# Tokens transposed by quarters of the model dimension, seven swapped slots, and the expert slices moved on GpSimd's queue

**Profiler page.** The page is one execution under the profiler, slowest core; times in us unless marked ns, Lnnn a source line. Parts: engine busy times, 40 slices in busy tenths (PEclk is TensorE's granted clock), DMA queues, the critical chain, the costliest instruction groups (busy, mean ns, idle before and its releaser), DMA issues.

```text
span 1101.0 us, 19053 instructions
## 1 busy us (share of the span) xinstructions
PE 1086.3 (99%) x7865; PEld 889.1 (81%) x7865; DVE 481.5 (44%) x939; ACT 312.0 (28%) x669; POOL 8.4 (1%) x20
## 2 busy tenths in 40 slices
PE   8999999899999999999999999999999999999998
PEld 8999964577688888888888888888888888888886
DVE  6898852235553433334334333442343324433332
ACT  5566531222122333223212222222132212222210
POOL 1000000000000000000000000000000000000000
PEclk9999999999999999999999999999999999999999
DMA  7676349948531010011001100110011001000111
GB/s 258 225 267 228 112 159 359 384 165 249 158 96 39 20 49 10 1 29 39 11 1 29 49 1 3 34 43 1 1 39 39 1 1 40 18 1 32 45 48 48
DMA packets 39957, 91.65 MB, mean 83 GB/s; under 512 B 5184, under 2 KB 5440, under 8 KB 39872
## 3 DMA queue, kind: packets, MB, share of 16 engines
q1 hardware_dynamic: 39872, 90.42, 24.7%
HBM read 82.02 MB, written 4.72 MB: 79 GB/s over the span
## 4 chain that ended last, share of the span: by engine, by line
PE 96%; DMA 2%; ACT 1%; DVE 1%; issue 0%; SPq 0%; POOL 0%; POOLq 0%; ACTq 0%
PE ps L1111 24%; PE ps L1110 24%; PE ps L1109 24%; PE pj L1091 6%; PE pj L795 4%; PE ps L826 4%; PE ps L857 3%; PE ps L972 1%; PE ps L1044 1%; DMA wslot<-in_moe_w_dram 1%; PE ps L810 1%; PE ps L1004 1%; PE pj L910 1%; DMA w1late<-in_moe_w_dram 1%; PE pj L780 1%; PE ps L780 1%
## 5 line engine op out<-in xcount | busy, mean ns | idle before, releaser
L1111 PE MATMUL ps<-w2hl,hsp 128*128 128x512 f32 x1152 | 452.1, 392 | 0.0
L1110 PE MATMUL ps<-w2hl,hsp 128*128 128x512 f32 x1152 | 450.6, 391 | 0.0
L1109 PE MATMUL ps<-w2hl,hsp 128*128 128x512 f32 x1152 | 449.2, 390 | 0.1
L715 DVE SCALAR_TENSOR_TENSOR hsp<-pj,hsp 128x384 fp32r<-128x384 f32 x382 | 191.0, 552 | 523.1 <-ACT hsp L465 523.1
L465 ACT ACTIVATE hsp<-pj 128x384 fp32r<-128x384 f32 x382 | 162.3, 492 | 650.5 <-PE pj L1091 650.5
L1111 PEld LDWEIGHTS ps<-w2hl,hsp 128*128 128x128 f32 x1152 | 216.2, 188 | 45.9
L1109 PEld LDWEIGHTS ps<-w2hl,hsp 128*128 128x128 f32 x1152 | 216.4, 188 | 43.6 <-issue 1.3
L1110 PEld LDWEIGHTS ps<-w2hl,hsp 128*128 128x128 f32 x1152 | 216.2, 188 | 42.0
L723 DVE SCALAR_TENSOR_TENSOR acc<-ps,p_cur,acc 128x512 f32<-128x512 f32 x126 | 93.6, 743 | 12.8 <-PE ps L1111 12.8
L1091 PE MATMUL pj<-ct,a_cur 128*128 128x384 f32 x288 | 68.2, 338 | 0.0
L1091 PEld LDWEIGHTS pj<-ct,a_cur 128*128 128x128 f32 x288 | 53.2, 187 | 9.4
(11 more groups left out here) (153 smaller groups left out, 512.0 us busy)
## 6 DMA issues: line engine op xcount, KB each, us to landing
wslot<-in_moe_w_dram SPq DMA_DIRECT2D x68, 512.0 KB, 7.0
w1late<-in_moe_w_dram SPq DMA_DIRECT2D x56, 256.0 KB, 5.4
w2raw<-in_moe_w_dram SPq DMA_DIRECT2D x56, 256.0 KB, 2.6
vb<-in_v_dram SPq DMA_DIRECT2D x8, 650.0 KB, 4.0
qT<-in_q_dram SPq DMA_DIRECT2D x8, 576.0 KB, 3.8
out_dram<-acc SPq DMA_DIRECT2D x16, 256.0 KB, 2.0
kT<-in_k_dram SPq DMA_DIRECT2D x7, 576.0 KB, 6.1
a_all<-ast SPq DMA_DIRECT2D x28, 128.0 KB, 2.3
```

The source lines that it names most:

```text
L715: V.scalar_tensor_tensor(out=hsp[par][:, 1, ft, :], in0=hidden_bank(n, ft)[:, :CH], scalar=0.0, in1=hsp[par][:, 0, ft, :].bitcast(FP32), o ...
L1109: M(ps[4 + tt][:, :], hi, w[:, 0, ft, :], start=(ft == 0), stop=False)
L1110: M(ps[4 + tt][:, :], hi, w[:, 1, ft, :], start=False, stop=False)
L1111: ins = M(ps[4 + tt][:, :], lo, w[:, 0, ft, :], start=False, stop=(ft == FT - 1))
```

**Starting point.**

- three runs: 1101.11, 1101.81, 1103.79 us, median 1101.81
- profiled execution: 1102.92 us, span 1101.0 us
- TensorE busy: 1086.3 us, 99% of the span
- VectorE, ScalarE, GpSimd busy: 481.5, 312.0, 8.4 us
- granted TensorE clock: 1.0 over the whole span
- read and written in HBM: 82.02 MB and 4.72 MB
- chain that ended last: PE 96%, DMA 2%, ACT 1%, DVE 1%

**Computes.**

```python
q_p, k_p = phi(q), phi(k)                       # phi: project to 128, subtract max|.|, exp of + and -
num = einsum('bhsf,bhfd->bhsd', q_p, einsum('bhsf,bhsd->bhfd', k_p, v))
x = num / (einsum('bhsf,bhf->bhs', q_p, k_p.sum(2))[..., None] + 1e-6)   # then [2304, 512]

logits = x @ phi                                # first mixture, [2304, 32]
d = exp(logits - logits.max(0)); d /= d.sum(0) + 1e-9
slot_input = d.T @ x                            # [32, 512], 4 slots for each expert
slot_out[e] = maximum(slot_input[e] @ w1[e], 0) @ w2[e]
c = exp(logits - logits.max(1)); c /= c.sum(1) + 1e-9
x = c @ slot_out

P = exp(x @ w_gate - max)                       # second mixture
for _ in range(8):
    P /= P.sum(1) + 1e-9; P /= P.sum(0) + 1e-9; P *= N / E
out = sum over e of P[:, e] * (maximum(x @ w1[e], 0) @ w2[e])
```

**Patch.** The tokens are transposed by quarters of the model dimension (`x_transpose(q)`: quarter `q // 5`, group of tiles `q % 5`), into two small tensors in place of one large one, so that the space of `xT` is free for slots. Four of these transposes are put between the last unit's attention matmuls, and logits are summed quarter by quarter. The routing exponentials are taken straight from PSUM with a maximum per row; a scale per group of rows is applied to the summed result. Slots that held `xT` are loaded as soon as the attention's `kp` and `qp` are read for the last time. Seven chunks (39 to 45) go to new slots in the space of the tokens, three after the second block of the slot-input matmuls and four after the last. The `keep_warm` calls between the last groups of w2 are dropped, `w2first` gets a space of its own, both w2 are laid out on the host with 4 KB contiguous for each partition, and `move_a` is issued by GpSimd. The gate's maximum and the normalization start one step later.

```diff
-LATE_FROM = 2
+LATE_STEPS = [2, 4, 6, 8]
-SINK_AT = 3
+SINK_AT = 4
-W2_AT = 22
+W2_AT = BASE_SLOTS + 4
+SLOT_ORDER = (list(range(LATE, BASE_SLOTS)) + [1] + list(range(BASE_SLOTS + QP_SLOTS, BELOW)) + list(range(BASE_SLOTS, BASE_SLOTS + QP_SLOTS))
+              + [0, BELOW, BELOW + 1])
+SWAPPED = 7
+SWAPPED_EARLY = 3
+XT_COPIES = "DDDAAADADADADADADADA"
...
 def slot_of(n):
...
+    if NSLOT <= n < NSLOT + SWAPPED:
+        return n, 1
     return SLOT_ORDER[n % NSLOT], n // NSLOT + 1
...
-    xT = at("xT", [P, KT, N], XT0)
+    xT = [at("xT_even", [P, N], C1 + 16032), at("xT_odd", [P, N], C1)]
...
         def load_chunk(eng, n):
             s, _ = slot_of(n)
-            if n >= NSLOT:
+            if NSLOT <= s < NSLOT + SWAPPED_EARLY:
+                eng.wait_ge(spart_half, 1)
+            elif s >= NSLOT:
+                eng.wait_ge(spart_ready, 1)
+            elif n >= NSLOT:
                 eng.wait_ge(chunk_used, SLOT_ORDER.index(s) + 1)
...
             sp.wait_ge(pj_ready, 2 * NG * U)
-            for n in range(EARLY, BASE_SLOTS - LATE_EARLY):
+            load_chunk(sp, EARLY)
+
+            sp.wait_ge(kv_ready, 2 * U)
+            for n in range(EARLY + 1, BELOW - QP_SLOTS - 1):
                 load_chunk(sp, n)
-            sp.wait_ge(divided, NI * U)
-            for n in range(BASE_SLOTS - LATE_EARLY, BEFORE_LATE):
-                if n == BASE_SLOTS + 2:
-                    sp.wait_ge(lgp_ready, 2)
+            sp.wait_ge(num_ready, NI * U)
+            for n in range(BELOW - QP_SLOTS - 1, BELOW - 1):
+                load_chunk(sp, n)
+
+            sp.wait_ge(lgp_ready, 2)
+            for n in range(BELOW - 1, BEFORE_LATE):
                 load_chunk(sp, n)
...
-                if p >= 2:
-                    done = LATE_PASSES[1 if p == 2 else 3][1]
-                    sp.wait_ge(a_hi, 6 if p == 2 else 8)
-                    sp.wait_ge(a_lo, 6 if p == 2 else 8)
-                    for g, e in enumerate(done):
-                        move_a(sp, g, e)
...
+            for p in (1, 3):
+                pool.wait_ge(a_hi, 5 + p)
+                pool.wait_ge(a_lo, 5 + p)
+                for g, e in enumerate(LATE_PASSES[p][1]):
+                    move_a(pool, g, e)
...
+            act.wait_ge(cmax_found, 1)
+            A(ex_l[:, :S // 2], ps[4][:, :S // 2], ACT.Exp, bias=sm[:, 1:2], accum_out=sm[:, 2:3]).then_inc(d_exp, 1)
+            A(ex_l[:, S // 2:S], ps[5][:, :S // 2], ACT.Exp, bias=sm[:, 1:2], accum_out=sm[:, 3:4])
+            A(ex_l[:, S:S + LEFT], ps[5][:, S // 2 - LEFT:S // 2], ACT.Exp, bias=sm[:, 1:2]).then_inc(d_exp, 1)
...
+            def x_transpose(q):
+                kt, i = q // 5, q % 5
...
+                for n, T in enumerate(range(BT * i, min(BT * i + BT, NT))):
+                    ins = TR(ps[q % 4][:, P * n:P * n + P], x_sb[:, T, P * kt:P * kt + P], ident[:, :])
+                ins.then_inc(xt_ready, 1)
...
+            x_transpose(0)
+            t_shifted(U - 1, 1)
+            kv(U - 1, 1, 1)
+            x_transpose(1)
+            t_shifted(U - 1, 2)
+            x_transpose(2)
+            numer(U - 1, 0)
+            x_transpose(3)
+            for i in range(1, NI):
+                numer(U - 1, i)
...
+            for q in range(4, 10):
+                x_transpose(q)
+            for kt in range(KT):
+                logits(kt)
+                if kt + 2 < KT:
+                    for q in range(5 * kt + 10, 5 * kt + 15):
+                        x_transpose(q)
...
                     if hf == 1 and fc > 0:
                         pe.wait_ge(ct_act, 1)
-                        keep_warm((0, 8, 26, 34)[fc], ps[2])
...
-                            gate_maximum(step)
+                            gate_maximum(step - 1)
...
+    for name in ("moe_w2", "moe2_w2"):
+        laid[name] = laid[name].reshape(E, FT // 2, 2, P, D).transpose(0, 1, 3, 2, 4).reshape(E, FT // 2, P, 2 * D)
```

More of the change, by code:

```diff
@@ L52 @@
 LATE = 2
-LATE_EARLY = 0
-XT_SLOTS = 9
+FEATURE_SLOTS = 9
+QP_SLOTS = 5
 CHUNKS = 4 * E
-W2_AT = 22
+W2_AT = BASE_SLOTS + 4
 LATE_AT = 8
-BELOW = BASE_SLOTS + XT_SLOTS
-SLOT_ORDER = (list(range(LATE, BASE_SLOTS)) + list(range(LATE_EARLY, LATE)) + list(range(LATE_EARLY)) + [BELOW, BELOW + 1]
-              + list(range(BASE_SLOTS, BELOW)))
+BELOW = BASE_SLOTS + FEATURE_SLOTS
+SLOT_ORDER = (list(range(LATE, BASE_SLOTS)) + [1] + list(range(BASE_SLOTS + QP_SLOTS, BELOW)) + list(range(BASE_SLOTS, BASE_SLOTS + QP_SLOTS))
+              + [0, BELOW, BELOW + 1])
 NSLOT = len(SLOT_ORDER)
+SWAPPED = 7
+SWAPPED_EARLY = 3
+SWAPPED_AT = [0, 2, 4, 1, 3, 5, 6]
+XT_COPIES = "DDDAAADADADADADADADA"
 BEFORE_LATE = 2 * CHUNKS + KT
@@ L67, in late_count, with late_pass, copies_of_xt @@
     return sum(KT * len(es) for _, es in LATE_PASSES[:p]) + kt * len(LATE_PASSES[p][1])
+def late_pass(step):
+    for p, at in enumerate(LATE_STEPS):
+        if at <= step < at + 2:
+            return p, step - at
+    return None, 0
+def copies_of_xt(q, engine):
+    return XT_COPIES[:q + 1].count(engine)
 def slot_of(n):
@@ L123, in build @@
     wslot = [at(f"wslot{i}", [P, F], SL0 + SLOT * i if i < BASE_SLOTS else XT0 + SLOT * (i - BASE_SLOTS) if i < BELOW
-                else SL0 - SLOT if i == BELOW else C3 - N * 4 - 2 * D * 4)
-             for i in range(NSLOT)]
+                else SL0 - SLOT if i == BELOW else C3 - N * 4 - 2 * D * 4 if i < NSLOT else X0 + 2 * SLOT + SLOT * SWAPPED_AT[i - NSLOT])
+             for i in range(NSLOT + SWAPPED)]
+    hs1, hT0, hT1 = [at(name, shape, SL0 + SLOT * SLOT_ORDER[i])
+                     for i, (name, shape) in enumerate((("hs1", [P, F]), ("hT0", [P, FT, P]), ("hT1", [P, FT, P])))]
@@ L159, in build @@
         q_loaded, k_loaded, v_loaded = sem("q_loaded"), sem("k_loaded"), sem("v_loaded")
-        slot_loaded = [sem(f"slot_loaded{i}") for i in range(NSLOT)]
+        slot_loaded = [sem(f"slot_loaded{i}") for i in range(NSLOT + SWAPPED)]
         pj_ready = sem("pj_ready")
@@ L219, in hidden_bank, with xt_psum, xt_view @@
             return ps[ft % HB]
[L221 to L232, removed]
+        def xt_psum(q):
+            if q % 5 < B:
+                return ps[q % 4][:, :]
+            return ps[q % 4][:, :B * LEFT].rearrange("p (b s) -> p b s", b=B)
+        def xt_view(q):
+            kt, i = q // 5, q % 5
+            if i < B:
+                return xT[kt % 2][:, S * i:S * i + BT * P]
+            return xT[kt % 2][:, :].rearrange("p (b s) -> p b s", b=B)[:, :, BT * P:]
         def st_view(hf):
@@ L409, in _ @@
                     q_features(u, 0, 1)
[L412 to L416, removed]
+            for q, engine in enumerate(XT_COPIES):
+                if engine == "A":
+                    act.wait_ge(xt_ready, q + 1)
+                    A(xt_view(q), xt_psum(q), ACT.Copy).then_inc(xt_act, 1)
+            act.wait_ge(cmax_found, 1)
+            A(ex_l[:, :S // 2], ps[4][:, :S // 2], ACT.Exp, bias=sm[:, 1:2], accum_out=sm[:, 2:3]).then_inc(d_exp, 1)
+            A(ex_l[:, S // 2:S], ps[5][:, :S // 2], ACT.Exp, bias=sm[:, 1:2], accum_out=sm[:, 3:4])
+            A(ex_l[:, S:S + LEFT], ps[5][:, S // 2 - LEFT:S // 2], ACT.Exp, bias=sm[:, 1:2]).then_inc(d_exp, 1)
+            A(lg[:, :S // 2], ps[4][:, :S // 2], ACT.Copy)
             A(lg[:, S // 2:S], ps[5][:, :S // 2], ACT.Copy)
             A(lg[:, S:S + LEFT], ps[5][:, S // 2 - LEFT:S // 2], ACT.Copy).then_inc(lg_act, 1)
-            act.wait_ge(d_shift, 1)
-            A(d_tok[:, :, :], d_tok[:, :, :], ACT.Exp).then_inc(d_exp, 1)
+            act.wait_ge(cmax_spread, 1)
             act.wait_ge(cmax_stored, 1)
-            A(ex_l[:, :], lg[:, :S], ACT.Exp, bias=sm[:, 1:2], accum_out=sm[:, 2:3]).then_inc(d_exp, 1)
+            A(sm[:, 24:25], ps[1][:, 0:1], ACT.Exp, bias=sm[:, 0:1]).then_inc(group_scaled, 1)
+            act.wait_ge(spart_ready, 1)
+            act.wait_ge(dsum_inverted, 1)
+            A(spart[:, :], ps[2][:, :], ACT.Copy, scale=sm[:, 27:28]).then_inc(spart_stored, 1)
             act.wait_ge(ltok_shift, 1)
             A(c_tok[:, :, :], l_tok[:, :, :], ACT.Exp).then_inc(c_exp, 1)
-            act.wait_ge(spart_ready, 1)
-            act.wait_ge(dsum_inverted, 1)
-            A(spart[:, :], ps[2][:, :], ACT.Copy, scale=sm[:, 3:4]).then_inc(spart_stored, 1)
             for hf in range(2):
@@ L478, in pair @@
                             A(p_tok[:, :, :].rearrange("p t e -> p (t e)"), ps[3][:, :NT * E], ACT.Exp, bias=sm[:, 5:6]).then_inc(p_exp, 1)
-                        p = (step - LATE_FROM - 1) // 2
-                        if first and j < NC and 2 * p + 1 == step - LATE_FROM and p in range(len(LATE_PASSES)):
+                        p, part = late_pass(step)
+                        if first and j < NC and part == 1:
                             if p == 2:
@@ L563, in divide, with x_transposed @@
                 ins.then_inc(divided, 1)
+            def x_transposed(q):
+                dve.wait_ge(xt_ready, q + 1)
```

(180 more changed lines are left out.)

46 lines of the change are left out of this document (20 added, 26 removed).

**Estimate beforehand.** TensorE's dense pass fills most of the span; before it, the first mixture's end waits for a full, late-started weight queue. Savings of 8.8, 2, 1.2 and 1.5 sum to 13.5 us, less 1.5 kept back: 1090 us, range 1085 to 1096.

**Outcome.** Faster: a run takes 0.51% less time than it did.

Four runs of the changed kernel gave 1096.03 to 1097.57 us, median 1096.67, beside 1102.17 us for the kernel before on the same chip. The ratio is 0.9949 with a 95% interval of 0.9932 to 0.9967: 5.5 us faster, less than half of the 12 us that were forecast. The profiled execution took 1097.57 us with a span of 1095.0 us and a mean granted clock of 0.996.

The account below looks back on a forecast made before the run.

Parts of the forecast that it names:

- The stretch ahead of the second mixture: Up to the second mixture's first slice at 211.47 us: weight waits shrink, saving 8.8 us, plus about 2 and some 1.2.
- nine earlier chunks and seven swapped ones: Weight queue: nine chunks while attention ends, seven before the first is used; last w2 chunk lands at about 193 us.
- the logits' last matmul: End of attention: token transposes that fill idle places there give some 1.2 us.
- routing: Between the logits' copy and the slot-input matmuls: exponentials straight from PSUM shorten 4.9 us by about 2 us.
- the stretch from the second half of w2 on: From 189.73 to 211.47 us: only TensorE's own work remains, 12.9 us in place of 21.7, 8.8 us saved.
- the one on the late passes: Last late pass: loads no longer queue behind the slices' moves; up to 2.0 us of idle matmuls, counted as 1.5.
- the 1.5 us that the forecast kept back for new waits: No place named: 1.5 us held back from the 13.5 us sum for new waits on copies.
- the strongest way to the other side: Without identity transposes, clock halves over some 20 us of matmuls, adding 20 us, about 1110; no own chance, slower overall 0.04.
- weaker rival: Third late pass waits because GpSimd issues sixteen moves too slowly; they have about 20 us; no own chance, slower overall 0.04.

**Why the prediction was wrong.**

The prediction forecast 1090 us and the kernel took 1096.67. The main cause of what was measured: weights that land earlier bring the second mixture's start forward by 11.4 us, and the slices' moves on GpSimd's queue cost about 5.9 us later. With these moves alone the kernel before took 1107.20 in place of 1101.26 us. With the early loading undone, and three chunks more held back than in the kernel before, the changed kernel took 1105.84 us, the moves' loss included.

The stretch ahead of the second mixture came out near the forecast in its sum, in part by luck. The prediction said that the first mixture waits for a weight queue that starts late, that nine earlier chunks and seven swapped ones bring the last w2 chunk in at about 193 us, before TensorE asks for it, and that the first slice of the second mixture moves forward by 12.0 us in all; it moved by 11.36, from 211.47 to 200.11 us. The mechanism is in the trace: from 131 to 155 us the queue moved 232 and 254 GB/s in place of 90 and 89, and at 155 us it was 3.7 MB, seven chunks, ahead. (Three of the nine had been loaded ahead of the logits before the change too.) But the last chunk landed at 196.2 us and the last group waited 1.27 us for it, although w2 came faster than the prediction assumed: 408 in place of 386 GB/s, about 2.3 us over its 32 chunks by an estimate from these rates. No run tried the new layout of w2 alone, so its share is open. The other parts differ too: the logits' last matmul ended 2.5 us earlier (1.2 were forecast), routing gave 1.5 (2 forecast), the slot-input stage took 0.4 us longer, and the stretch from the second half of w2 on gave 7.8 (8.8 forecast).

The step that failed is the one on the late passes: "the loads of the last late pass no longer stand behind the slices' moves on one queue", counted as 1.5 us gained. It measured about 5.9 us lost; the 1.5 us that the forecast kept back for new waits covered a part of it. Two things were wrong with the step. The gain was read too high: its 2.0 us were the idle time before one weight load into TensorE (1.4) and before one matmul (0.5), close to one wait counted twice, and the matmuls had waited 0.53 us. And a second queue was taken for a second path. Both queues feed the same 16 engines, which were full in the changed kernel from 261 to 279 us (shares of 1.01 to 1.07): alone on SyncE's queue the moves filled 91% of the engines at 206 GB/s; beside the loads, from 267 to 275 us, GpSimd's queue had 58.7% and SyncE's 45.5% of them. The Trainium skill, "DMA: Bandwidth & Descriptors", section "Issuing engines are not separate DMA queues", says that transfers of all issuers run on the same 16 engines and interleave; these two shares agree.

While the moves stood first on one queue, they landed 2.3 us after issue in the median and the loads were 0.5 us late. Run side by side, they landed after 7.7 us in the median and 12.0 at most; the last 0.17 of their 2.10 MB took from 274 to 277.92 us, beside loads that nobody needed before 290. ScalarE waited for them, to write the staging buffer that they read, VectorE for ScalarE, and TensorE for VectorE, 3.87 us.

The price of that wait was underestimated for a second reason. The prediction named the clock as the strongest way to the other side, but sought it in the first mixture, where it stayed at 1.00. It fell where TensorE waited in the second: 0.50 from 279 to 285 us, behind the idle 3.87 us, which made 12 matmuls take 3.64 in place of 1.92 us and cost about 2.6 us. The prediction's weaker rival, that GpSimd issues the moves too slowly for the third late pass, was close by place and wrong by mechanism: GpSimd issued sixteen moves in 7.9 us, SyncE in 10.1.

Three runs bear this out. With a second staging buffer, and moves and loads side by side as before, the kernel took 1092.31 us: late moves cost nothing once nobody waits for them. With the moves back on SyncE it took 1093.59, with 2.03 us of waits for loads. With the loads held until the moves had landed it took 1097.36: the moves then landed in time, at 209 GB/s on GpSimd's queue, and the loads came late in their place. So it is not GpSimd's queue that is slow. Neither order that was tried left TensorE without a wait, but in both the engines stood idle between moves and loads, nearly 3 us with the loads held and about 1 us with the moves on SyncE, so it is not shown that no order would; a hold of only those loads that are needed at 290 was not tried.

What is open: the kernel with the second staging buffer was 1.6 us above the 1090.73 that are left of 1096.67 without the loss of 5.94. In its profile the first slice started 1.0 us later than in that of the changed kernel, and the clock fell for a while at 206 us; what sets these was not tried.

**What to carry to other kernels.**

Moving transfers to another engine's queue bought another order here, not more bandwidth: add up the engine time of all that is in flight before the next deadline, and see which transfer somebody waits for. An urgent transfer did better first on a shared queue (1093.59 us) than beside others on its own (1096.67); one buffer more, so that nobody waits for it, did as well (1092.31, with intervals that overlap). Loads held until other transfers had landed left the engines idle for nearly 3 us. Work that only fills a wait for data gains nothing by being dropped while the data comes no earlier (1101.55 against 1101.07 us), and a wait on TensorE costs the time behind it too, if the clock falls.

**What the runs showed of the hardware.**

Moves of 32 partitions to 32 others within SBUF got 206 GB/s from SyncE's queue and 209 from GpSimd's, at 91% busy engines; w2 chunks into 128 partitions got 386 and 408. The Trainium skill, "SBUF — State Buffer", section "Door 1: The DMA port swizzle", says that 32 partitions reach half of the ports and gives about 218 GB/s as their limit; the two rates of the moves lie just below it.

Loads into 128 partitions were not always that fast: with the loads held, those of the last late pass, in pieces of 2 KB, had the engines to themselves and got 250 GB/s from 274 to 280 us, at 91% busy, and then 393 to 408 from 280 to 283. What held them back is not shown.

The w2 chunks, laid out with 4 KB contiguous for each partition in place of two pieces of 2 KB, came at 408 GB/s from 181 to 193 us; before it was 386 in the same stretch, with both queues full.

An issue of a move took GpSimd 0.49 us in the median and SyncE 0.59, and the quickest moves landed after 2.3 us from either.

TensorE kept its full clock through idle times of 0.53 and 1.50 us with matmuls between them (moves back on SyncE), and was at 0.50 behind one of 3.87 us (changed kernel). The length of one wait does not tell it alone: with the second staging buffer the clock was 0.51 from 206 to 209 us, where the waits just before were 0.46 and 1.04 us.
